# Rounding q on ScalarE in a fused attention, expert and feed-forward kernel: another order, more heads, and other steps for small sums

**Trace summary.** One profiled execution on the slowest core, in us unless ns is written; L12 is line 12 of the kernel. 1 busy time (PEld: TensorE's weight loads), 2 busy tenths in 40 slices (PEclk: granted clock), 3 DMA queues, 4 the chain that ended last, 5 costly groups with the idle time before them and its releaser, 6 DMA issues.

```text
span 1084.2 us, 18550 instructions
## 1 busy us (share of the span) xinstructions
PE 1068.6 (99%) x5797; PEld 918.6 (85%) x5798; DVE 442.5 (41%) x1139; ACT 414.0 (38%) x874; POOL 332.5 (31%) x413
## 2 busy tenths in 40 slices
PE   9999999999999999999999999999999999999998
PEld 9999999988788888888888888888888888888887
DVE  6677767786222252222473333223223323222222
ACT  5887889843222242222362222222222222222222
POOL 8988889954365222112020010001001001000000
PEclk9999999999999999999999999999999999999999
DMA  9987888244711142121230000001001101000001
GB/s 233 219 201 178 209 232 224 88 174 134 270 39 48 43 160 77 48 78 46 100 136 21 20 30 29 19 0 48 19 10 39 29 10 39 0 0 10 30 1 39
DMA packets 59186, 90.22 MB, mean 83 GB/s; under 512 B 7936, under 2 KB 32512, under 8 KB 59136
## 3 DMA queue, kind: packets, MB, share of 16 engines
q1 hardware_dynamic: 53376, 70.72, 23.6%
q0 software_dynamic: 5760, 18.89, 5.1%
HBM read 70.18 MB, written 19.41 MB: 83 GB/s over the span
## 4 chain that ended last, share of the span: by engine, by line
PE 92%; ACT 2%; DMA 2%; DVE 2%; issue 2%; POOL 1%; POOLq 0%; ACTq 0%; DVEq 0%
PE psum L1323 8%; PE psum L1325 8%; PE psum L1324 8%; PE psum L1316 8%; PE psum L1314 8%; PE psum L1315 8%; PE psum L1022 5%; PE psum L1254 4%; PE psum L1260 4%; PE psum L1257 4%; PE psum L1223 4%; PE psum L1227 4%; PE psum L1231 4%; PE psum L997 3%; PE psum L983 2%; PE psum L984 2%
## 5 line engine op out<-in xcount | busy, mean ns | idle before, releaser
L2144 DVE TENSOR_TENSOR g<-psum,g 128x512 f32<-128x512 f32 x96 | 66.3, 692 | 292.2 <-ACT g L1577 292.2
L1577 ACT ACTIVATE g<-psum 128x512 f32<-128x512 f32 x96 | 57.4, 599 | 305.3 <-PE psum L1316 304.5
L1323 PE MATMUL psum<-w_hi,gT_hi 128*128 128x512 f32 x384 | 151.4, 394 | 0.0
L1325 PE MATMUL psum<-w_hi,gT_lo 128*128 128x512 f32 x384 | 149.7, 390 | 0.0
L1324 PE MATMUL psum<-w_lo,gT_hi 128*128 128x512 f32 x384 | 149.6, 390 | 0.0
L1314 PE MATMUL psum<-x2T,win_hi 128*128 (+1 forms) x384 | 149.6, 390 | 0.0
L1316 PE MATMUL psum<-x2T,win_lo 128*128 (+1 forms) x384 | 149.6, 389 | 0.0
L1315 PE MATMUL psum<-x2T,win_hi 128*128 (+1 forms) x384 | 149.5, 389 | 0.0
L952 POOL DMA_INDIRECT out<-o_out,out_rows x20 | 21.5, 1075 | 409.0 <-ACT o_out L1597 404.5
L1022 PE MATMUL psum<-v_sb,pT 128*128 128x74 f32 x704 | 101.4, 263 | 0.6 <-DVE pT L1863 0.6
L1850 DVE CUSTOM_DVE_ANT_0 s_msk<-psum,mask_sb 128x260 f32<-128x260 f32 (+1 forms) x192 | 76.3, 403 | 54.6 <-PE psum L984 29.8
(11 more groups left out here) (315 smaller groups left out, 1905.3 us busy)
## 6 DMA issues: line engine op xcount, KB each, us to landing
qk_raw<-qkT SPq DMA_DIRECT2D x32, 390.0 KB, 5.9
stage<-w SPq DMA_DIRECT2D x12, 1024.0 KB, 7.7
qk_raw<-qkT SPq DMA_DIRECT2D x32, 198.0 KB, 6.5
x<-y_rows SPq DMA_DIRECT2D x24, 256.5 KB, 2.7
vT_sb<-vT SPq DMA_DIRECT2D x16, 384.0 KB, 5.9
v_sb<-vP SPq DMA_DIRECT2D x16, 384.0 KB, 6.2
x_rows<-x_sb SPq DMA_DIRECT2D x16, 384.0 KB, 3.4
win_raw<-w SPq DMA_DIRECT2D x16, 256.0 KB, 3.9
```

Of the source, the lines that this page charges most:

```text
L1323: pe.matmul(psum[:, OB[t], :], gh, hi, start=(f == 0), stop=False)
L1325: return pe.matmul(psum[:, OB[t], :], gT_lo[:, f % 4, t * P:(t + 1) * P], hi, start=False, stop=(f == F2C - 1))
L2144: dve.tensor_tensor(g32[:, f % 2, :], psum[:, FB[f % 2], :], g32[:, f % 2, :], ALU.mult)\
```

**Old kernel.**

| | before |
|---|---|
| median of 3 runs | 1085.51 us (1084.75 to 1085.57) |
| time of the profiled execution | 1086.0 us |
| its span in the trace | 1084.2 us |
| TensorE matmul busy | 1068.6 us (99%) |
| VectorE busy | 442.5 us (41%) |
| ScalarE busy | 414.0 us (38%) |
| GpSimd busy | 332.5 us (31%) |
| granted TensorE clock | 1.00 throughout |

**Computes.**

```python
# attention: 4 batches, 8 heads, 768 positions, head size 64, 4 sinks, window 128
scores = scale * (q @ k.T)
keep = is_sink | ((rel >= 0) & (rel < window))
scores = np.where(keep, scores, -1e9)
a = np.exp(scores - scores.max(-1))
a = a / (a.sum(-1) + 1e-9)
x = (a @ v)                              # regrouped to [3072, 512]
# one expert of eight for each token
logits = x @ w_gate + modality_bias[modality_id]
e_idx = np.argmax(logits, axis=1)
gate_w = softmax(logits)[e_idx]
out[mask] = gate_w[mask] * (np.maximum(x[mask] @ w1[e], 0.0) @ w2[e])
# dense layer
h = out @ w_in
return (h / (1 + np.exp(-1.702 * h))) @ w_out
```

**Modification.** For a pair of heads, ScalarE's copy that spreads the sinks now comes ahead of its rounding of q. Odd heads from 17 on are rounded by ScalarE too, six steps behind the even head of the pair, and no longer by GpSimd. GpSimd takes the low parts of six pieces of weights between the heads and not of eight; the other two come behind its gather and its count of the tiles. TensorE's ranking of the first batch moves from step 34 to 35, its sorting from 22 to 23, each with a wait ahead of the next `weigh_gates` for the reader of the bank that both use. Three small operations of VectorE move: the sum of the gates from step 30 to 36, its reciprocal from 34 to 40, one sum of logits from the second step of the tail to the fourth.

```diff
--- before.py
+++ after.py
@@ -61,7 +61,7 @@
     VW_AT, VW_NEXT, VW_LEAD = 1, 9, 4
     EXP_AT, RANK_AT_STEP = 38, 46
     WARM_UP = 7
-    OPEN_RANK_STEP, OPEN_INV_STEP = 34, 22
+    OPEN_RANK_STEP, OPEN_INV_STEP = 35, 23
     CH = DM // P
     FC = F // P
     F2C = F2 // P
@@ -69,7 +69,8 @@
     GROUPS = NTILE // GT
     LEAD = 4
     OPEN, OPEN_LOAD = 2, 6
-    ROUND_FROM = 5
+    ROUND_EVEN, ROUND_ODD = 10, 17
+    OPEN_LATE = 6
     OPEN_PARTS, OPEN_BACK, WIN_AT = 16, 21, 2
     OPEN_RANK, OPEN_INV, OWN_INV, IOTA_AT = 448, 504, 384, 256
     YW = DM + 1
@@ -128,13 +129,17 @@
                 return g
         return None
 
-    def rounds_q(g):
-
-        return ROUND_FROM <= g < B * PAIRS
-
-    def spread_count(g):
-
-        return g + 1 + len([k for k in range(g + 1) if rounds_q(k)])
+    def rounds_q(h):
+
+        return h >= (ROUND_ODD if h % 2 else ROUND_EVEN)
+
+    def sinks_spread(g):
+
+        return g + 1 + len([h for h in range(2 * g) if rounds_q(h)])
+
+    def q_rounded(h):
+
+        return h // 2 + 1 + len([k for k in range(h + 1) if rounds_q(k)])
 
     def each_step(step):
 
@@ -670,11 +675,11 @@
                     pool.wait_ge(scores_ready, r * (SLOT * QT) + (slot + 1 - SLOT) * QT)
                     pool.sem_inc(waited_pool, 1)
                 raw_q, raw_k = qk_raw[0:D, slot, 0:S], qk_raw[:, slot, S:QK]
-                by_act = g % 2 == 0 and rounds_q(g // 2)
+                by_act = rounds_q(g)
                 if not by_act:
                     pool.tensor_copy(q_st[0:D, slot, :], raw_q).then_inc(qk_rounded, 1)
                 pool.tensor_copy(k_hi[:, slot, :], raw_k).then_inc(qk_rounded, 1)
-                pool.wait_ge(qk_rounded, g * 2 - len([k for k in range(2, g + 1, 2) if rounds_q(k // 2)]))
+                pool.wait_ge(qk_rounded, g * 2 - len([h for h in range(g + 1) if rounds_q(h)]))
 
                 def low_q():
                     pool.tensor_tensor(q_st[D:P, slot, :], raw_q, q_st[0:D, slot, :].bitcast(F32), ALU.subtract)\
@@ -687,7 +692,7 @@
                 if by_act:
                     low_k()
                     pool.wait_ge(qk_split, g * 2 - 1)
-                    pool.wait_ge(q_rounded_sinks_spread, spread_count(g // 2) - 1)
+                    pool.wait_ge(q_rounded_sinks_spread, q_rounded(g))
                     low_q()
                     pool.wait_ge(qk_split, g * 2)
                 else:
@@ -822,7 +827,7 @@
                 split_qk(*divmod(h, SLOT))
                 if h in between:
                     between[h]()
-                if OPEN_BACK <= h < OPEN_BACK + OPEN_PARTS // 2:
+                if OPEN_BACK <= h < OPEN_BACK + OPEN_LATE:
                     split_open(h - OPEN_BACK)
 
             gather_open()
@@ -847,7 +852,7 @@
             then(pool.tensor_copy(seen[:, PRE, :], batch_sum[:, B - 2, :]))
             pool.sem_inc(tiles_seen, 1)
 
-            for j in range(OPEN_PARTS // 2, OPEN_PARTS * 3 // 4):
+            for j in range(OPEN_LATE, OPEN_PARTS * 3 // 4):
                 split_open(j)
 
             pool.wait_ge(rows_known, 1)
@@ -1038,6 +1043,10 @@
                 if part == 0:
                     pe.wait_ge(wg_loaded, 32)
                     pe.wait_ge(vt_loaded[g % 2], g // 2 * 16 + 16)
+                    if g == PAIRS + OPEN_RANK_STEP // (2 * QT) + 2:
+                        pe.wait_ge(open_keyed, 1)
+                    if g == 2 * PAIRS + OPEN_INV_STEP // (2 * QT) + 2:
+                        pe.wait_ge(open_indexed, 1)
                     if g == 2 * PAIRS + OPEN_INV_STEP // (2 * QT) + 1:
                         pe.wait_ge(open_marked, QT)
                     if g:
@@ -1048,7 +1057,7 @@
                               sink_w[:, c, :].rearrange("p (a e) -> p a e", e=E)[:, ::1 + P // E, :],
                               start=True, stop=True)
                 if part:
-                    pe.wait_ge(q_rounded_sinks_spread, spread_count(g))
+                    pe.wait_ge(q_rounded_sinks_spread, sinks_spread(g))
                     pe.wait_ge(sink_w_ready, 1)
                     pe.matmul(psum[:, VW_ps, SINK_AT:SINK_AT + SINK_W], vT_sinks[:, g % 2, :],
                               sink_w[:, c, :], start=True, stop=True).then_inc(vw_ready, 1)
@@ -1449,9 +1458,12 @@
                     pack_sinks(b, n // QT - 1)
                 g = ahead(b * HT + n, 0)
                 if n < HT and g is not None:
-                    if rounds_q(g):
+                    spread_sinks(g)
+                    if rounds_q(2 * g):
                         round_q(2 * g)
-                    spread_sinks(g)
+                g = ahead(b * HT + n, QT)
+                if n < HT and g and rounds_q(2 * g + 1):
+                    round_q(2 * g + 1)
                 for t, after in enumerate((8, 9, 11, 12)):
                     g = ahead(b * HT + n, after)
                     if n < HT and g and g > 1:
@@ -1774,9 +1786,9 @@
                 if n == 28:
                     dve.wait_ge(open_exped, 1)
                     then(dve.tensor_reduce(o_gate[:], o_exps[:], AX.X, ALU.add))
-                if n == 30:
+                if n == 36:
                     then(dve.tensor_scalar(o_gate[:], o_gate[:], 1e-9, None, ALU.add))
-                if n == 34:
+                if n == 40:
                     dve.reciprocal(o_gate[:], o_gate[:]).then_inc(open_gated, 1)
                 if n == OPEN_RANK_STEP + 2:
                     dve.wait_ge(open_ranked, 1)
@@ -1837,7 +1849,7 @@
                 if n == 45:
                     then(add_heads(B - 1, H - 2))
                     add_biases(own)
-                if n == HT + 1:
+                if n == HT + 3:
                     add_head(H - 2)
 
             def mask_scores(b, n):
```

**Predicted.** The prediction took TensorE to set the pace, busy 12.42 of 12.94 us in a pair of heads. Its terms, 7.1 - 1.2 - 0.5 = 5.4 us less, gave 1080.1 us, with a range of 1078.2 to 1083.4 us.

**Outcome.** The edit hardly moved the run time (-0.41%).

The changed kernel takes 1081.03 us (median of 20 runs, 1080.10 to 1085.82) against 1085.59 us of the kernel before in as many runs: 4.56 us (0.4%) less, a ratio of 0.9959 with a 95% interval of 0.9951 to 0.9967. The profiled execution took 1081.14 us, with a span of 1079.4 us (1084.2 before). TensorE's busy time went from 1068.6 to 1069.6 us, ScalarE's from 414.0 to 418.9, GpSimd's from 332.5 to 327.1.

The account below looks back on a forecast made before the run.

Parts of the forecast that it names:

- the order of two ScalarE operations: In the pairs of heads: with the spread ahead of q's rounding, all eleven TensorE waits of 0.52 us go, 5.6 us.
- Ranking and sorting one step later: TensorE's ranking and sorting: starting one step later removes their waits of 1.2 and 0.3 us for the previous pair's sink values.
- Odd heads' rounding on ScalarE: In the last eight pairs: ScalarE becomes as long as TensorE or 0.2 us longer; 0.15 us each, 1.2 us given back.
- The same rounding as room for GpSimd: In the pairs: without the move GpSimd, busy 12.51 of 13.08 us, would become the limit; the move only makes room.
- Pieces and sums "worth nothing by themselves": The moved small sums and pieces of weights: claimed to be worth nothing by themselves.
- Transfers behind the attention: Behind the attention, TensorE's 0.9 us gather wait: the chain moves along, but transfers don't get shorter; half a microsecond taken off.
- 7.1 - 1.2 - 0.5: Whole kernel: 7.1 us of TensorE waits removed, less 1.2 for odd heads' rounding and 0.5 for transfers, gives 5.4 us.

**Why the prediction was right, and which of its steps missed.**

**The main cause is the order of two ScalarE operations, and it was forecast.** ScalarE has a copy that spreads the sinks, and it rounds q. Before, the copy stood behind a rounding of 0.82 us, and TensorE waited 0.52 us for it in each of eleven pairs of heads, 5.6 us in all. Put first it holds TensorE up no more: the waits are gone from the trace, and the two groups of twelve scores ahead of the ranking take 12.38 and 12.30 us in place of 12.94 and 12.86. With this alone put into the kernel before, the time fell from 1086.31 to 1082.05 us. With this alone taken out of the changed kernel, it rose to 1093.34 us: eleven waits came back, 6.2 us in all, and TensorE's granted clock fell from 1.00 to 0.50 for a while, which cost another 6.4 us.

The forecast was 5.4 us less, 1080.1 us; measured were 4.56 us less, 1081.03 us. The sum lies inside the range that was given, 1078.2 to 1083.4 us. But hardly one of its smaller terms had its size, and that their errors nearly cancel is luck.

**Ranking and sorting one step later, forecast 1.5 us.** This step failed. Both waited for the previous pair's sink values, 1.2 and 0.3 us, and the forecast laid that to the step at which they start. The sorting brought about 0.6 us (the stretch with it took 13.52 us with the order alone and 12.95 us with the step moved, without the odd rounding). For the ranking, most of the wait came from elsewhere: a small VectorE sum of the gates ahead of it took 1.39 us until a GpSimd operation ended. With that sum at 0.89 us in the kernel with the order alone, the wait was 0.7 us; with the sum moved away and the ranking at its old step it was 0.3 us. Both moves together brought 0.1 us over the kernel with the order alone: they saved 0.95 us in the ranking's own twelve scores and gave 0.8 back in the next twelve, where the added wait for the reader of its bank holds TensorE for 0.59 us. The forecast didn't price that wait, though it stood in the diff. With the ranking put back and the wait taken out, the kernel took 1082.34 us, a ratio of 0.9965: no gain either, as the sum, still at its new step, then fell into a long GpSimd operation and took 1.37 us.

**Odd heads' rounding on ScalarE, forecast as 1.2 us given back.** The mechanism was right, the size too small: 2.1 us. ScalarE went from 11.6 of 12.9 us of a pair to 12.1 of 12.6, and no TensorE wait is listed for it; it shows as pairs of 12.56 to 12.88 us where they take 12.32 to 12.61 with the odd heads back on GpSimd. The forecast compared busy time with busy time, as if an engine could be busy without a gap; each of the eight roundings cost 0.26 us and not 0.15. With the odd heads put back the kernel took 1080.30 us, 0.7 us less than the full change; against the runs of before beside each, a ratio of 0.9946 against 0.9959.

**The same rounding as room for GpSimd.** It was forecast that without it GpSimd would become the limit. Half right. Within the pairs it did not: with the order alone put into the kernel before, they take 12.3 to 12.6 us. At the attention's end it did: there TensorE waits 2.34 us for GpSimd's count of the tiles. But six pieces of weights between the heads and not eight make that room just as well: with the odd heads back on GpSimd and six pieces there is no such wait, and with the odd heads on ScalarE and eight pieces there is none either. The change does both and pays for both.

**Pieces and sums "worth nothing by themselves".** This step failed too. With two pieces moved behind the heads, GpSimd has six back to back, 7.5 us long, where VectorE has small operations on the path to the first expert. Two of them take 1.16 and 1.22 us, not 0.17, each until the end of a piece, and TensorE waits 0.9 us; up to the next expert's second layer 1.6 us are lost. With eight pieces between the heads again the wait was gone and the kernel took 1079.73 us, 1.3 us less, with a ratio of 0.9938 against its own runs of before. The moved sum of logits did help. In the kernel before it took 0.96 us in the same way, until GpSimd's piece ended, and TensorE waited 0.60 us for the transposed probabilities that VectorE moves behind it:

```profile
219.66 0.96 DVE L1711 TENSOR_TENSOR lg<-lg,lg_parts 128x48 f32<-128x48 f32 x1
...
221.33 0.67 PE L1022 MATMUL psum<-v_sb,pT 128*128 128x74 f32 x4 [0.60 <-DVE pT L1863]
```

Now it takes 0.20 us and that wait is gone. The moved sum of the gates is counted with the ranking above.

**Transfers behind the attention, forecast 0.5 us lost.** There was none: the wait for the gather is 0.9 us as before. The chain moved with the attention's end.

So the forecast's 7.1 - 1.2 - 0.5 stands against these terms from the traces. The order brings about 6.0 us: the kernel with the order alone is 6.5 us shorter than the kernel before from score matmul 48 to 180, and 0.5 of that is the VectorE sum that met GpSimd for a shorter time. With this 0.5, 0.7 for ranking and sorting and 0.6 for the moved sum of logits, less 2.1 for the odd heads and 1.6 for the pieces, the sum is 4.1 us. The two traces differ by 4.1 us from score matmul 48 to the second layer of the expert behind the first. Each term is from one trace, so tenths are not to be leaned on.

**What stays open.** That the odd heads' rounding costs the 2.1 us is shown; that the time goes through late probabilities and not another of ScalarE's outputs is argued from its missing idle time and not shown. Eight pieces between the heads and the odd heads on GpSimd, both at once, were run only with the old steps, where TensorE waited 2.34 us for GpSimd; what they take with the new steps is open.

**What to carry to other kernels.**

When an engine has two things to do for others, put first the one that someone waits for soon: by the code TensorE needs the rounded q eight steps later and the spread one step later, and the order alone was worth some 4 of 1086 us. A helper engine with 90% of its time taken has no free room for 0.8 us more, even where the sum of busy times still about fits: here each such rounding cost TensorE 0.26 us, a third of its length. And look at what a moved piece of GpSimd's work will stand beside: two pieces out of the way of one wait cost 1.6 us in a place where VectorE had short operations on the path. Each added wait needs its own line in the sum.

**What the runs showed of the hardware.**

**Small VectorE operations last until a GpSimd operation ends.** In the traces of all eight kernels a `TENSOR_SCALAR` of 6 or 18 numbers a partition, or two of them, took 0.49 to 1.39 us and ended 0.02 to 0.03 us behind a GpSimd tensor operation. Elsewhere the same operations take 0.17 us: so did the one of 6 numbers in the one kernel where it started just as the GpSimd operation ended. The kernel before:

```profile
93.92 1.82 POOL L680 TENSOR_TENSOR q_st<-qk_raw,q_st 64x768 fp32r<-64x768 f32 x1
94.38 1.39 DVE L1778 TENSOR_SCALAR o_gate<-o_gate 128x6 f32<-128x6 f32 x1
```

Here 93.92 + 1.82 = 95.74 and 94.38 + 1.39 = 95.77. In the changed kernel the same operation took 0.50 us (97.85 to 98.35, GpSimd's until 98.32), in the kernel with the order put back 1.10 us (100.17 to 101.27, until 101.24). A sum of two operands in SBUF did so too (0.96 us before, 1.19 with the order alone, 0.20 when free). A reciprocal (0.18 us in the kernel before, in the middle of a GpSimd operation) and operations with an operand in PSUM did not: the low part of the sinks' values, which reads PSUM, took 0.36 or 0.37 us every time in all traces. The time shows as the operation's length and not as idle time before it, so no view of waits lists it. The Trainium skill, "SBUF — State Buffer", section "SBUF: two separate sides", describes a port pair that VectorE, for some kinds of operation, and GpSimd hold "for the whole instruction"; the ends above agree with it.

**TensorE's clock fell behind short idle times.** It was never idle for long: in the kernel with the order put back it was busy 1.06, 1.74 and 1.52 us of three stretches of 2 us when the granted clock left 1.00 for 0.50, its longest waits were 1.20 and 0.48 us, and the two groups of twelve scores there took 17.2 and 15.0 us in place of some 12.9. In the kernel with the odd heads back on GpSimd a wait of 0.59 us ahead of the gate products was followed, 2.5 us later, by some 6 us at 0.50 in the profiled execution, while the changed kernel with the same wait kept 1.00. With the order and the ranking both put back the fall came at the end of a wait of 0.68 us for the spread. One such fall costs as much as the whole change brings: with the ranking put back, three of twelve runs had a mean clock of 0.997 and took 1085.95 to 1086.55 us, and the others took 1081.76 to 1082.60. How often it comes differs. None of nine runs with the rounding first beside the odd heads kept a mean clock of 1.0; 14 of 30 of the kernel before did, 19 of 30 of the four other kernels with the spread first, and 16 of 20 of the changed kernel. So the eleven waits alone are not shown to bring the clock down; the two kernels in which it always fell have them beside the odd heads' rounding.
